# Empty steps placed in front of the last three tiles; the last stage's first rows weighed by VectorE; stale y rows stored as well

**Trace summary.** One profiled execution on the slowest core, in us unless ns is written; L12 is line 12 of the kernel. 1 busy time (PEld: TensorE's weight loads), 2 busy tenths in 40 slices (PEclk: granted clock), 3 DMA queues, 4 the chain that ended last, 5 costly groups with the idle time before them and its releaser, 6 DMA issues.

```text
span 1170.7 us, 22131 instructions
## 1 busy us (share of the span) xinstructions
PE 1119.8 (96%) x6693; PEld 936.1 (80%) x6694; DVE 596.6 (51%) x697; ACT 383.1 (33%) x533; POOL 412.8 (35%) x400
## 2 busy tenths in 40 slices
PE   7996969999999999999999999499999999999998
PEld 6885958888888888888888887388888888888887
DVE  5887828457575655745657555543532313142120
ACT  4775124434343433532434343212111112111111
POOL 5540246536364372563636546422110202010000
PEclk9997889999999999999999999799999999999999
DMA  9888267857687587685767769521111101110001
GB/s 334 282 280 307 82 162 223 208 143 206 158 206 192 136 201 172 165 204 122 207 173 197 184 151 207 142 73 54 54 52 39 54 36 55 55 36 18 18 10 63
DMA packets 217205, 165.72 MB, mean 142 GB/s; under 512 B 178528, under 2 KB 180192, under 8 KB 217120
## 3 DMA queue, kind: packets, MB, share of 16 engines
q1 hardware_dynamic: 191440, 86.56, 28.7%
q0 software_dynamic: 18032, 62.66, 19.6%
q10 hardware_dynamic: 7680, 15.73, 3.6%
HBM read 95.19 MB, written 28.31 MB: 105 GB/s over the span
## 4 chain that ended last, share of the span: by engine, by line
PE 78%; DMA 5%; issue 2%; POOL 2%; DVE 1%; ACT 1%; ACTq 0%; POOLq 0%; SPq 0%; DVEq 0%
PE A_ps L1282 8%; PE A_ps L1284 8%; PE A_ps L1283 8%; PE H_ps L1282 7%; PE H_ps L1283 7%; PE H_ps L1284 7%; PE Y_ps L1282 7%; PE Y_ps L1283 7%; PE Y_ps L1284 7%; DMA hTp<-hp 3%; PE X_ps L1284 1%; PE C_ps L1284 1%; PE X_ps L1283 1%; PE C_ps L1283 1%; PE X_ps L1282 1%
## 5 line engine op out<-in xcount | busy, mean ns | idle before, releaser
L498 POOL TENSOR_TENSOR wL<-raw,wH 128x1024 f32 (+1 forms) x68 | 174.9, 2572 | 127.5 <-ACT wH L721 120.9
L1029 DVE COPY hc<-hTp 128x2048 uint16<-128x2048 uint16 x55 | 119.0, 2163 | 134.6 <-DMA hTp<-hp 134.6
L1282 PE MATMUL H_ps<-wH,xTH 128*128 (+1 forms) x424 | 167.8, 396 | 9.6 <-DVE xTL L1017 5.7
L1282 PE MATMUL A_ps<-x2TH,wH 128*128 128x512 f32 (+1 forms) x456 | 174.7, 383 | 1.4 <-DVE x2TL L1090 1.4
L1284 PE MATMUL A_ps<-x2TH,wL 128*128 128x512 f32 (+1 forms) x456 | 172.6, 378 | 0.0
L1283 PE MATMUL A_ps<-x2TL,wH 128*128 128x512 f32 (+1 forms) x456 | 172.5, 378 | 0.0
L1282 PE MATMUL Y_ps<-wH,hTH 128*128 x424 | 165.1, 389 | 3.6 <-issue 3.6
L1283 PE MATMUL H_ps<-wL,xTH 128*128 (+1 forms) x424 | 166.6, 393 | 0.0
L1284 PE MATMUL H_ps<-wH,xTL 128*128 (+1 forms) x424 | 166.4, 393 | 0.0
L1284 PE MATMUL Y_ps<-wH,hTL 128*128 x424 | 165.0, 389 | 0.0
L1283 PE MATMUL Y_ps<-wL,hTH 128*128 x424 | 165.0, 389 | 0.0
(11 more groups left out here) (212 smaller groups left out, 1616.9 us busy)
## 6 DMA issues: line engine op xcount, KB each, us to landing
raw<-weights POOLq DMA_DIRECT2D x68, 512.0 KB, 4.6
y_rows<-ys ACTq DMA_DIRECT2D x53, 256.0 KB, 2.8
vS<-vW SPq DMA_DIRECT2D x24, 520.0 KB, 4.7
qs<-qT SPq DMA_DIRECT2D x24, 256.0 KB, 5.5
out<-raw SPq DMA_DIRECT2D x24, 256.0 KB, 2.0
kB<-kW SPq DMA_DIRECT2D x12, 446.0 KB, 5.9
raw<-weights SPq DMA_DIRECT2D x8, 512.0 KB, 5.3
x_rows<-x_front SPq DMA_DIRECT2D x16, 256.0 KB, 6.7
```

Source lines behind the costliest of these rows:

```text
L498: pool.tensor_tensor(wL[:, bass.ds(at, CH)], raw[j][:], wH[:, bass.ds(at, CH)].bitcast(F32), ALU.subtract).then_inc(w_split, 1)
L1029: dve.tensor_copy(hc[:].bitcast(U16).rearrange("p k (c two) -> p two k c", two=2), hTp[:].rearrange("p (two k) c -> p two k c", two=2)).th ...
L1282: mm(out_, xH, wH_, start=first, stop=False)
```

**Starting point.**

| | us |
|---|---|
| median of 3 runs | 1175.29 (1171.78 to 1177.32) |
| profiled execution, its own time | 1172.26 |
| its span | 1170.7 |
| PE busy | 1119.8 (96% of the span) |
| DVE busy | 596.6 |
| ACT busy | 383.1 |
| POOL busy | 412.8 |

**Computes.**

```python
def _moe_ref(x, w_gate, w_noise, noise, w1, w2):
    logits = x @ w_gate
    noise_scale = np.log1p(np.exp(x @ w_noise))
    noisy_logits = logits + noise_scale * noise
    top2 = np.argpartition(-noisy_logits, 2, axis=1)[:, :2]
    ...
    for e in range(E):
        for k in range(2):
            mask = top2[:, k] == e
            h = np.maximum(x[mask] @ w1[e], 0.0)
            out[mask] += top2_w[mask, k, None] * (h @ w2[e])
    return out

def _moe2_ref(x, w1, w2, w3, w_out):
    h = np.maximum(np.maximum(x @ w1, x @ w2), x @ w3)
    return h @ w_out
```

**Modification.**

`nfront` is the number of real tiles less `LAST` = 3 and `missing` is 55 less the number of real tiles. Every tile number at or above `nfront` is raised by `missing` in the tables, so the empty steps are `nfront` to 51 (50 and 51 with 53 real tiles) and the last three steps, 52 to 54, are always real. ScalarE stores `Y_ps` in every step, the empty ones too. GpSimd no longer weighs the first token group; VectorE does, after it has split one more block of weights. The 28 transposes of `keep_warm` are gone. The two tables of how many stores GpSimd waits for are worked out ahead of VectorE's loop, one of them is dropped, and the weights `wt` are worked out there too. The fill of `y_dram` begins at row 44 * 128 instead of 48 * 128, and the loops of ScalarE and TensorE end four tiles sooner, with the rest unrolled.

```diff
--- before.py
+++ after.py
@@ -57,7 +57,8 @@
 MID = N // 2
 K_AT = ({1: (0, 1), 2: (2,), 3: (3,)}, {0: (0,), 1: (1,), 2: (2,), 3: (3,)})
 XG = U // 3
-SURE = TOPK * U // 2 * 2
+LAST = 3
+SURE = (TOPK * U - LAST) // 2 * 2
 
 
 def build(nc, qT, kW, vW, wgn, noise, weights, out):
@@ -117,9 +118,9 @@
         seg = hm[1][:, 0:NE * U].rearrange("p (e u) -> p e u", e=NE)
         wofs_i = sb("wofs_i", [P, T], I32)
         wwait_i = sb("wwait_i", [P, T], I32)
-        ntiles_i = sb("ntiles_i", [P, 1], I32)
-        nstored_i = sb("nstored_i", [P, 2], I32)
+        nfront_i = sb("nfront_i", [P, 1], I32)
         nfirst_i = sb("nfirst_i", [P, 2], I32)
+        sb("to_row_10", [P, 2], I32)
         wready_i = sb("wready_i", [P, T], I32)
         pieces_i = sb("pieces_i", [P, 3 + T], I32)
         free_i = sb("free_i", [P, NE, EP], I32)
@@ -158,6 +159,8 @@
         ohs = sb("ohs", [P, TOPK, NE, U], F32, sc)
         Mb = sb("Mb", [P, NE, U], BF16, sc)
         slot_f = sb("slot_f", [P, TOPK, U], F32, sc)
+        slot_s = sb("slot_s", [P, TOPK, U], F32, sc)
+        slot_l = sb("slot_l", [P, TOPK, U], I32, sc)
         col_i = sb("col_i", [P, TOPK, U], I32, sc)
         col_f = sb("col_f", [P, TOPK, U], F32, sc)
         col_b = sb("col_b", [P, TOPK * U], F16, sc)
@@ -288,8 +291,6 @@
         r_done = sem("r_done")
         r_stores = sem("r_stores")
         wt_ready = sem("wt_ready")
-        ab_weighed = sem("ab_weighed")
-        x2_first = sem("x2_first")
         w_landed = [sem(f"w_landed{i}") for i in range(2)]
         w_first = [sem(f"w_first{i}") for i in range(2)]
         w_last = [sem(f"w_last{i}") for i in range(2)]
@@ -548,36 +549,25 @@
 
 
             pool.wait_ge(y_filled, 16)
-            pool.wait_ge(r_stores, 4)
-            pool.wait_ge(wt_ready, 1)
-
-            def stored(counts, lowest):
-                for j in range(2):
-                    n = pool.value_load(counts[0:1, j:j + 1], min_val=lowest, max_val=16 * (T // 2 + 1))
-                    pool.wait_ge(y_stored[j], n)
-                    apart()
-
-            stored(nfirst_i, 16 * (NE // 2 - 1))
+            pool.wait_ge(r_stores, 1)
+            for j in range(2):
+                n = pool.value_load(nfirst_i[0:1, 1 - j:2 - j], min_val=16 * (NE // 2 - 1), max_val=16 * (T // 2 + 1))
+                pool.wait_ge(y_stored[j], n)
+                apart()
+
             def gather_first_rows(u):
                 for k, dst in enumerate((ga_first[u], gb_first[u])):
                     pool.indirect_dma_start(out=dst, out_offset=None, in_=y_dram,
                                             in_offset=bass.IndirectOffsetOnAxis(ap=slot_i[:, k, u:u + 1], axis=0)
                                             ).then_inc((g_landed + g_first)[u], 16)
 
-            gather_first_rows(0)
-            gather_first_rows(1)
-            a, b = ga_first[0], gb_first[0]
-            pool.wait_ge(g_landed[0], 32)
-            pool.tensor_scalar(b, b, wt[:, 1, 0:1], None, ALU.mult).then_inc(ab_weighed, 1)
-            pool.tensor_scalar(a, a, wt[:, 0, 0:1], None, ALU.mult).then_inc(ab_weighed, 1)
-            pool.wait_ge(ab_weighed, 2)
-            pool.tensor_tensor(a, a, b, ALU.add).then_inc(x2_first, 1)
-            gather_first_rows(2)
-            gather_first_rows(3)
+            for u in range(GT):
+                gather_first_rows(u)
             for j in range(2):
                 pool.wait_ge(xT_landed[j], 16 * ((T + 1 - j) // 2))
             pool.wait_ge(xTL_ready, T)
-            stored(nstored_i, 16 * (NE // 2))
+            for j in range(2):
+                pool.wait_ge(y_stored[j], 16 * ((T + 1 - j) // 2))
 
             def gather2(u, r, j):
                 pool.wait_ge(g_landed[j], 32 * r)
@@ -686,13 +676,6 @@
                 act.wait_ge(y_ready, t + 1)
                 act.dma_start(y_dram[bass.ds(t * P, P), :], ys[j][:]).then_inc(y_stored[j], 16)
 
-            def y_out_if_any(t, r, j):
-
-                with act.If(ntiles > t):
-                    y_out(t, r, j)
-                with act.Else():
-                    act.sem_inc(y_ready, 1)
-
             def xTH_copy(t, j, first=False):
                 act.wait_ge(x_joined, t + 1)
                 if not first:
@@ -752,7 +735,6 @@
                     high_due(t + 2)
                     y_out(t, i + 1, j)
             act.wait_ge(y_filled, 16)
-            ntiles = act.value_load(ntiles_i[0:1, 0:1], min_val=NE, max_val=T)
             for t in range(SURE, T):
                 if t + 2 < T:
                     first_planes(t + 2)
@@ -761,7 +743,7 @@
                 if t + 3 < T:
                     xTH_copy(t + 3, (t + 1) % 2)
                 high_due(t + 2)
-                y_out_if_any(t, t // 2, t % 2)
+                y_out(t, t // 2, t % 2)
 
 
             def x2TH_copy(g, n, j, first=False):
@@ -942,17 +924,21 @@
             step(dve.tensor_tensor_scan(small[:, 1], seg[:, 0, 1:1 + NE], small[:, 0], 0.0, ALU.mult, ALU.add))
             tend = small[:, 1]
             step(tt(small[:, 2], tend, small[:, 0], ALU.subtract))
+            nfront, missing = small[:, 6, 0:1], small[:, 6, 1:2]
+            step(ts(nfront, small[:, 1, NE - 1:NE], -float(LAST), None, ALU.add))
+            step(ts(missing, small[:, 1, NE - 1:NE], -1.0, float(T), ALU.mult, ALU.add))
             step(tt(R[12][:], inc[:], BACK, ALU.add))
             step(stt(out=R[0][:], in0=small[:, 2].unsqueeze(2).to_broadcast([P, NE, U]), scalar=float(P),
                      in1=R[12][:], op0=ALU.mult, op1=ALU.add))
             step(tt(ohs[:], oh[:], R[0][:].unsqueeze(1).to_broadcast([P, TOPK, NE, U]), ALU.mult))
             step(dve.tensor_reduce(slot_f[:], ohs[:].rearrange("p k e u -> p k u e"), axis=AX.X, op=ALU.add))
-            step(dve.tensor_copy(slot_i[:], slot_f[:]))
-            step(ts(col_i[:], slot_i[:], 7, None, ALU.arith_shift_right))
+            step(dve.tensor_copy(slot_l[:], slot_f[:]))
+            step(ts(col_i[:], slot_l[:], 7, None, ALU.arith_shift_right))
             KU = TOPK * U
             cflat = "p k u -> p (k u)"
-            dve.tensor_copy(col_b[:], col_i[:].rearrange(cflat))
             step(dve.tensor_copy(col_f[:], col_i[:]))
+            step(ts(slot_s[:], col_f[:], nfront, missing, ALU.is_ge, ALU.mult))
+            tt(col_b[:], col_f[:].rearrange(cflat), slot_s[:].rearrange(cflat), ALU.add)
             step(stt(out=row_b[:], in0=col_f[:].rearrange(cflat), scalar=-float(P), in1=slot_f[:].rearrange(cflat),
                      op0=ALU.mult, op1=ALU.add))
             dve.wait_ge(const_step, 10)
@@ -965,7 +951,11 @@
                 tt(onehot_r[:, :, m], iota_rm[:, 0:P, m], row_b[:, m].unsqueeze(1).to_broadcast([P, P, KU // QT]),
                    ALU.is_equal).then_inc(r_onehot, 1)
 
-            tstart = small[:, 2]
+            step(ts(small[:, 3], small[:, 2], nfront, missing, ALU.is_ge, ALU.mult))
+            step(tt(small[:, 4], small[:, 2], small[:, 3], ALU.add))
+            step(ts(small[:, 3], tend, nfront, missing, ALU.is_gt, ALU.mult))
+            step(tt(small[:, 7], tend, small[:, 3], ALU.add))
+            tstart, tend_l, tend = small[:, 4], tend, small[:, 7]
 
             def all_tiles(row):
                 return row.unsqueeze(1).to_broadcast([P, T, NE])
@@ -976,8 +966,9 @@
             step(ts(first_i[:, 0], inc[:, :, GT - 1], float(P - 1), None, ALU.add))
             step(ts(first_i[:, 1], first_i[:, 0], 7, None, ALU.arith_shift_right))
             step(ts(small[:, 3], first_i[:, 1], 0.0, None, ALU.max))
-            step(tt(small[:, 4], small[:, 3], tstart, ALU.add))
-            step(dve.tensor_reduce(small[:, 5, 0:1], small[:, 4], axis=AX.X, op=ALU.max))
+            step(tt(small[:, 3], small[:, 3], small[:, 2], ALU.add))
+            step(dve.tensor_reduce(small[:, 5, 0:1], small[:, 3], axis=AX.X, op=ALU.max))
+            step(stt(out=slot_i[:], in0=slot_s[:], scalar=float(P), in1=slot_f[:], op0=ALU.mult, op1=ALU.add))
             dve.wait_ge(r_table, 1)
             ts(tokidx[:], G_ps[:, 0:T], float(MID), None, ALU.add).then_inc(r_done, 1)
             step(ts(et_i[:], et[:, 0:T], float(NE - 1), None, ALU.min))
@@ -1001,8 +992,8 @@
             step(dve.memset(pieces_i[:, 0:1], 0))
             step(dve.tensor_copy(pieces_i[:, 1:], et[:]))
             step(dve.memset(free_i[:], 1))
-            step(dve.tensor_copy(ntiles_i[:], small[:, 1, NE - 1:NE]))
-            ts(free_i[:, 1:, EP // 2:], small[:, 1, 0:NE - 1].unsqueeze(2).to_broadcast([P, NE - 1, EP // 2]), 1.0,
+            step(dve.tensor_copy(nfront_i[:], nfront))
+            ts(free_i[:, 1:, EP // 2:], tend[:, 0:NE - 1].unsqueeze(2).to_broadcast([P, NE - 1, EP // 2]), 1.0,
                None, ALU.add).then_inc(r_tiles, 1)
 
 
@@ -1046,6 +1037,16 @@
             xT_low(2, 0)
             x_join(3, 1, 1)
             h_join(1)
+
+            step(ts(small[:, 5, 1:2], small[:, 5, 0:1], nfront, missing, ALU.is_gt, ALU.mult))
```

(47 more changed lines are left out.)

**Estimate beforehand.** TensorE was taken to bound both stages meeting at the hole. A 14.5 us gain less 7 us of waits, 0.8 us routing and 1 us fill was summed as 6 us faster; forecast 1169.3 us, between 1164.5 and 1175.

**Outcome.** New time over old: 1.0086, so slower.

The kernel became slower: 1184.83 us (median of 4 runs, 1181.82 to 1186.01) against 1176.3 us (4 runs) for the kernel before, a ratio of 1.0086 with a 95% interval of 1.0057 to 1.0115 (the plain quotient of the two medians, 1.0073, lies inside it). The profiled execution took 1181.82 us with a span of 1179.7 us, 9.0 us over that of before.

What follows compares the result with a forecast made beforehand.

Steps and rivals of the forecast that it cites:

- a net gain of 7.5 us at the end of the expert stage: End of the expert stage: 14.5 us given back by the hole, less 7 us of added waits, gains 7.5 us.
- 1.8 us elsewhere: Outside that stage's end: four small steps in the routing chain cost 0.8 us, the larger fill perhaps 1 us.
- The hole closes to 3.5 us and gives back 14.5.: TensorE between last down and last stage: the 18.0 us hole shrinks to an estimated 3.5 us, giving back 14.5 us.
- The waits in front of up(52), up(53) and up(54) come to 11.5 us, and the stretch grows by 7.: TensorE before the last three ups: stalls of about 4, 4 and 3.5 us, 11.5 us against about 4.5 before.
- The empty steps cost through the single hp buffer and its transpose.: Empty steps: each still passes through hp, a DMA of 4.84 to 6.69 us plus VectorE's copies; up(52) waits for xTL.
- The fill may delay transposes by 1 us.: Fill of y_dram: 2.9 instead of 1.8 MB may delay transposes by 1 us.
- VectorE's weighing of the first group costs nothing.: End of the expert stage: VectorE, free after tile 54's h, weighs rows while the last down (about 5.6 us) runs.
- The table steps moved away shorten a wait.: Before the last down: TensorE's 3.63 us stall, partly from small table steps now moved, is re-timed; no separate gain given.
- The way to the other side that was named: Empty steps' h DMAs stretch and the fill's burst stalls early tiles: 8 us more, 1177 us; slower by over 0.5%: 0.06.

**Why the prediction was wrong.**

The prediction said 1169.3 us, in a range of 1164.5 to 1175, through a net gain of 7.5 us at the end of the expert stage less 1.8 us elsewhere. Measured were 1184.8 us, 0.86% (0.57 to 1.15%) slower than before. The forecast of a gain was wrong, and so was the range.

The main cause of the outcome: the move of the empty steps, which was to gain 7.5 us, lost some 2 to 3 us, and the longer fill of `y_dram` lost some 5 more. The trace of the changed kernel is 9.0 us longer than that of the kernel before. Of that, 5.5 us lie where the fill runs. At the end of the expert stage the stretch from VectorE's copy of tile 49 to the end of the last down matmul grew by 17.9 us (54.3 to 72.2), and the hole behind it shrank by 14.9 us (18.0 to 3.1): 3.0 us lost. The last stage took 1.4 us more, and the rest 0.9 us less.

Two runs bear this out. With the fill alone put back, from 2.9 to 1.8 MB, the ratio to before fell from 1.0086 to 1.0044, some 4.9 us. With the same small fill and the empty steps back at the end, stretch and hole are 52.1 and 20.7 us, against 71.7 and 3.1 with them in front: 19.6 us paid for 17.6 us got, and the two kernels' times (1.0029 and 1.0044 of before) are not told apart. The 0.29% (0.03 to 0.54%) left in the kernel with the empty steps at the end was not taken apart by runs; its trace has it in VectorE's weighing inside the hole and in a slow start of the last stage.

Step by step, with 50 and 51 as the empty steps and up(t) and down(t) as the two products of step t:

- **The hole closes to 3.5 us and gives back 14.5.** It closed to 3.1 us and gave 14.9 in the traces. Right.
- **The waits in front of up(52), up(53) and up(54) come to 11.5 us, and the stretch grows by 7.** This step failed by size, and it is the main one. The waits were 12.8 us, plus 2.1 in front of down(49), just before up(52), which the sum did not have, and the stretch grew by 17.9 us. Two more things were not in the sum. First, it took the matmuls at full clock: after each wait an up took 7.3 to 7.5 us instead of 5.7, 6.5 us over four products. Where the small-fill kernel's waits were filled with transposes of the identity of the right length the clock was full throughout, and the stretch fell by 2.4 us, to 69.3 (time 1.0032 of before), so most of the slow time lay in the shadow of other waits: up(52) started 24.3 to 24.8 us after the copy of tile 49 in seven kernels, whether down(49) in front of it had run slow (7.4 us) or at full clock (5.7 us). Second, the tile that follows the empty ones has its h turned by a DMA in 10.6 us, where the sum took 4.8 to 6.7 from steps after ScalarE's last weight copy.
- **The empty steps cost through the single hp buffer and its transpose.** Half of it. With the empty steps' transposes cut to an eighth up(52) started no sooner, 24.8 us after the copy of tile 49. ScalarE's copies of the weight blocks of the last stage, which fall in the same steps and wait for their loads, held the empty tile's ReLU nearly as long. With these copies a step later it started after 24.0 us; with both gone after 19.8 us, but the next two waits grew to 5.1 and 7.5 us and the stretch was 70.7 us, against 71.7. In the kernel before, the empty steps came after the last weight block; now they come before it ends. The trace of before showed ScalarE's in-order copies, and the prediction did not look at that queue.
- **The fill may delay transposes by 1 us.** Mis-sized: 4.9 us by the ratios with the fill alone put back, 4.7 us between these two traces and 5.5 us against before. The h transpose that runs beside it took 14.2 us, and 14.4 and 18.8 us in two more kernels with the fill of 2.9 MB, against 8.9 to 10.7 us in all eight with 1.8 MB; the wait of 3.7 us on TensorE behind it is again followed by a clock of 0.72 over 6 us.
- **VectorE's weighing of the first group costs nothing.** With the empty steps at the end it lengthened the hole by 2.7 us; with them in front, where VectorE has time during the last down, it was hidden as predicted: the second group was weighed by 763.5 us, ahead of the last down's end at 766.65. The missing transposes cost up to 1.5 us more: in five of the six kernels with the empty steps in front and a wait of 2.2 us before the first matmul of the last stage, half clock followed and that stage took 410.0 us; in the sixth it took 408.5, as in all three with 16 transposes there.
- **The table steps moved away shorten a wait.** With the empty steps at the end the wait in front of the last down fell from 3.6 to 1.8 us. Some 1.3 us of it is VectorE's copy of tile 52, which came that much sooner after the copy of tile 49 (35.1 against 36.4 us); a transpose of 5.9 instead of 6.7 us does the rest.
- **The way to the other side that was named**, long h DMAs in the empty steps and a longer burst of the fill, 8 us together, came true in its second half: the fill. The long DMA at the end was that of the tile behind the empty steps. Together the miss was about twice the 8 us. This way stood in one sentence and got 6% of the chances.

What stays open: why the transpose of the tile behind the empty steps took 7.9 to 12.6 us in every kernel with them in front. The weight loads, the y stores and the row gathers all run beside it; moving the gathers away left 8.0 us in one run, and the others were not tried. Also open is why one of VectorE's joins behind the fill took 2.9 to 3.9 us in the kernels with the small fill and 1.3 in the trace of before; it delays the copy right after it, while the copy after that comes at most 0.9 us late.

**What to carry to other kernels.**

An empty step is empty for one engine only. Before moving it, list what every other engine still owes in it, its share of prefetch and of in-order copies too, and ask which real work will now wait behind that; a hole at a stage's end, where nothing comes after in the pipeline, may be the cheapest place for it. When a wait is put in front of the bound engine, add the slow clock behind it to the price, as far as no later wait hides it. A wait also shrinks or grows with the speed of the work ahead of it, so compare when the work behind it starts, counted from a common mark. And test two suspects of one wait together as well as singly, since each may hide the other. A bulk copy that nobody waits for is not free either: 1.1 MB more of it cost 4.7 to 5.5 us through the transposes beside it.

**What the runs showed of the hardware.**

- TensorE's clock fell even after short waits: behind waits of 2.06 and 2.21 us in the changed kernel it was 0.67 and 0.68 over some 5 us, while behind the same wait of 2.2 us in front of the last stage it stayed at full rate in the kernel with the small fill. In front of down(49) it was 0.67 over 5 us behind waits of 2.1, 2.1 and 2.3 us in three kernels and 1.00 behind 1.9, 2.0 and 2.4 us in three others, so the length of the wait alone does not say it. Waits of 0.4 to 0.9 us behind transposes cost no clock, nor did two of 1.7 and 2.5 us.
- One and the same transpose of 128 x 2048 16-bit values, from VectorE's copy to its join, took 4.0 us with little beside it (tile 53's in the kernel with later gathers) and up to 18.8 us beside a fill of 2.9 MB.
